# Router products instead of filler products in the opening of an attention and mixture-of-experts kernel

## The diff under test

Unit 0's khat goes from GpSimd to VectorE. The copy of the first state out of PSUM goes from VectorE to ScalarE. The fillers around the two turns of x are left out; router pieces 0 and 1 run behind the first and second turn, and the pieces 2 and 3 at k = 0 of step 0. The loads of the router weights and of turned `w_out` are issued ahead of those of unit 2, and unit 2's values behind piece 2.

```diff
-        ROUTER_AT = {0: (0, 1), 1: (2, 3)}
+        EARLY_ROUTER = (0, 1)
+        ROUTER_AT = {0: (2, 3)}
...
                 if first and k in ROUTER_AT:
-                    if k == 0:
-                        pe.wait_ge(wr_in, 16)
                     for n in ROUTER_AT[k]:
                         pe_router(pe, n)
...
+        def act_first_state(act):
+
+            act.wait_ge(u_ready, 1)
+            for half in range(2):
+                r, e = slice(64 * half, 64 * half + HD), slice(HD * half, HD * (half + 1))
+                ins = act.activation(state[r, :, e], u_b[r, 0:PAIRS * 2 * HD].rearrange("p (a e) -> p a e", a=PAIRS)[:, :, e],
+                                     ACT.Copy)
+            ins.then_inc(state_ready, 1)
...
+        def khat_of(eng, b, c):
+            s = c % 2
+            eng.tensor_tensor(khat[:, s, :, :], unit_at(b, c)[:, :, 1, :], khat[:, s, :, :], ALU.mult)\
+               .then_inc(khat_ready, 1)
...
-                sp.wait_ge(scores_ready, 1)
-                load_unit(sp, 0, 2)
                 sp.dma_start(wr_sb[:, :, :], wr).then_inc(wr_in, 16)
                 sp.wait_ge(zeroed, 1)
                 sp.dma_start(x1_rows[TOKENS:TOKENS + 1, :], zeros[0:1, 0:ROW]).then_inc(zero_row_stored, 16)
                 for n in range(OUT_PIECES):
                     load_turned(n)
+                sp.wait_ge(scores_ready, 1)
+                load_qka(sp, 0, 2)
                 load_piece(2)
+                load_values(sp, 0, 2)
                 load_piece(3)
...
                 act_kt(act, 0, 0, early_tr_b)
+                act_first_state(act)
                 act_piece(act, 0)
...
                 act_xhi(act, 0, 1, early_xt_b)
+                for n in EARLY_ROUTER:
+                    act_router(act, n)
...
                 pe_y(pe, 0, 1, second_y_b, second_masked)
-                keep_warm(4, squares, bank[4])
                 pe_turn_x(pe, 0, 0, early_xt_b)
-                keep_warm(4, squares, bank[4])
+                pe.wait_ge(wr_in, 16)
+                pe_router(pe, EARLY_ROUTER[0])
                 pe_turn_x(pe, 0, 1, early_xt_b)
-                keep_warm(2, squares, bank[4])
+                pe_router(pe, EARLY_ROUTER[1])
...
                 own_qhat(0, 0)
+                khat_of(dve, 0, 0)
                 dve_rest(dve, 0, 1)
...
                 dve.wait_ge(consts_in, 16)
-                dve.wait_ge(zeroed, 3)
-                dve_state(dve, 0, 0)
                 dve_mask(dve, 0, 0)
...
                 pool.wait_ge(zeroed, 3)
-                pool.wait_ge(qka_in[0], 16)
-                pool_hats(pool, 0, 0, q_too=False)
                 pool.wait_ge(qka_in[1], 16)
                 pool_hats(pool, 0, 1, q_too=False)
```

More of the change, by code:

```diff
@@ L885, in qhat_of @@
                .then_inc(qhat_ready, 1)
+        def khat_of(eng, b, c):
+            s = c % 2
+            eng.tensor_tensor(khat[:, s, :, :], unit_at(b, c)[:, :, 1, :], khat[:, s, :, :], ALU.mult)\
+               .then_inc(khat_ready, 1)
         def pool_hats(pool, b, c, q_too=True):
[L889 to L892, removed]
+            pool.wait_ge(decay_done, un(b, c) + 1)
+            khat_of(pool, b, c)
             if q_too:
```

## The program it belongs to

```python
# per batch (4) and head (8): 768 positions, head size 48
for t in range(S):
    state = alpha[:, :, t, :, None] * state + k_t outer v_t
    y[:, :, t] = q_t @ state
x = y as 3072 rows of 384
# gated layer, width 1536
xn = x / sqrt(mean(x*x) + 1e-6) * rms_g
g = xn @ w_gate;  x = (g * sigmoid(g) * (xn @ w_val)) @ w_out
# 8 experts of width 1024, one per row
logits = x @ gate;  e = argmax(logits)
out = softmax(logits)[e] * sigmoid(x @ output_gate)[e] * (relu(x @ w1[e]) @ w2[e])
```

## Where the time went without the edit

| what | us |
|---|---|
| median of 3 runs (lowest, highest) | 869.41 (868.83, 872.48) |
| the profiled execution, its time / its span | 871.99 / 870.2 |
| TensorE busy, of the span | 856.7 (98%) |
| VectorE / ScalarE / GpSimd busy | 527.4 / 325.0 / 281.5 |
| granted clock of TensorE, 0 to 112 us | 1.00 in each stretch |
| TensorE busy from 20.0 to 25.5 us | 5.25 of 5.50 |
| VectorE: first scan of unit 0; one qhat product | 0.41; 0.69 |
| DMA from 15.0 to 16.5 us | 8 GB/s |

### Its profile

The page is one execution under the profiler, slowest core; times in us unless marked ns, Lnnn a source line. Parts: engine busy times, 40 slices in busy tenths (PEclk is TensorE's granted clock), DMA queues, the critical chain, the costliest instruction groups (busy, mean ns, idle before and its releaser), DMA issues.

```text
span 870.2 us, 19304 instructions
## 1 busy us (share of the span) xinstructions
PE 856.7 (98%) x8260; PEld 827.0 (95%) x8260; DVE 527.4 (61%) x1100; ACT 325.0 (37%) x567; POOL 281.5 (32%) x291
## 2 busy tenths in 40 slices
PE   7999999999999999999999999999999999999997
PEld 6799999999999999999999999999999999999997
DVE  6785728456346437428607507649777867768762
ACT  3453313223123213213303312246366646555732
POOL 3362425334315315404504402330233324232301
PEclk9999999999999999999999999999999999999999
DMA  7841212203103102202201000094566757666720
GB/s 267 339 130 46 68 44 75 83 11 101 47 10 110 47 1 84 83 1 76 74 18 38 2 1 28 11 413 144 210 260 273 288 202 306 243 269 239 316 89 23
DMA packets 24567, 110.32 MB, mean 127 GB/s; under 512 B 3528, under 2 KB 12380, under 8 KB 19618
## 3 DMA queue, kind: packets, MB, share of 16 engines
q1 hardware_dynamic: 20370, 98.06, 30.6%
q0 software_dynamic: 3968, 10.84, 3.3%
q10 hardware_dynamic: 144, 0.20, 0.1%
HBM read 99.62 MB, written 10.83 MB: 127 GB/s over the span
## 4 chain that ended last, share of the span: by engine, by line
PE 81%; DMA 1%; issue 1%; DVE 1%; POOL 0%; ACT 0%; POOLq 0%
PE bank L538 28%; PE bank L1337 15%; PE bank L577 14%; PE bank L1294 12%; PE bank L1313 3%; PE bank L421 2%; PE bank L469 1%; PE bank L1274 1%; PE bank L464 1%; DMA rows<-x_rows,row_token 1%; PE bank L429 1%; PE bank L450 1%; PE bank L1322 1%; PE bank L487 1%; PE bank L1260 0%
## 5 line engine op out<-in xcount | busy, mean ns | idle before, releaser
L538 PE MATMUL bank<-xnt_hi,wgv_hi 128*128 128x384 f32 (+1 forms) x648 | 212.4, 328 | 1.2 <-DVE h L844 0.6
L538 PE MATMUL bank<-xnt_hi,wgv_lo 128*128 128x384 f32 (+1 forms) x648 | 206.5, 319 | 0.0
L538 PE MATMUL bank<-xnt_lo,wgv_hi 128*128 128x384 f32 (+1 forms) x648 | 206.1, 318 | 0.0
L928 POOL TENSOR_TENSOR hid_lo<-h,hid_hi 128x384 fp32r<-128x384 f32 (+1 forms) x108 | 104.4, 970 | 291.7 <-ACT hid_hi L651 291.7
L838 DVE TENSOR_TENSOR sig<-bank,sig 128x384 f32<-128x384 f32 (+1 forms) x108 | 54.8, 508 | 171.0 <-ACT sig L655 168.0
L538 PEld LDWEIGHTS bank<-xnt_hi,wgv_hi 128*128 128x128 f32 x648 | 123.0, 190 | 5.5 <-issue 1.2
L538 PEld LDWEIGHTS bank<-xnt_lo,wgv_hi 128*128 128x128 f32 x648 | 123.0, 190 | 0.0
L538 PEld LDWEIGHTS bank<-xnt_hi,wgv_lo 128*128 128x128 f32 x648 | 122.9, 190 | 0.0
L1701 POOL DMA_INDIRECT out<-ey,row_token x31 | 42.2, 1360 | 206.0 <-DVE ey L1619 194.3
L655 ACT ACTIVATE sig<-bank 128x384 f32<-128x384 f32 (+1 forms) x108 | 49.3, 456 | 152.0 <-PE bank L538 151.8
L577 PE MATMUL bank<-wo_hi,hid_hi 128*128 128x400 f32 x288 | 99.7, 346 | 0.4 <-POOL hid_lo L928 0.2
(11 more groups left out here) (208 smaller groups left out, 1586.0 us busy)
## 6 DMA issues: line engine op xcount, KB each, us to landing
w_raw<-w SPq DMA_DIRECT2D x38, 1536.0 KB, 9.2
unit<-qka SPq DMA_DIRECT2D x22, 768.0 KB, 4.4
x_rows<-y SPq DMA_DIRECT2D x24, 192.5 KB, 2.7
vals<-v SPq DMA_DIRECT2D x24, 192.0 KB, 2.8
turned_too<-wo_turned SPq DMA_DIRECT2D x3, 576.0 KB, 7.4
landing<-wg SPq DMA_DIRECT2D x2, 768.0 KB, 10.3
landing<-wv SPq DMA_DIRECT2D x2, 768.0 KB, 10.2
land_d<-wo SPq DMA_DIRECT2D x2, 576.0 KB, 3.9
```

The lines of the kernel that those rows point to most:

```text
L538: mm = pe.matmul(gv_bank(k)[w][:, cols], wp[:, w, k, kc, :], xp[:, h, kc, cols], start=(kc == 0 and n == 0), stop=(kc == KC - 1 and n == 2))
L928: pool.tensor_tensor(hidden(hid_lo, i)[:, k, cols], h32[:, k % 2, cols], hidden(hid_hi, i)[:, k, cols].bitcast(F32), ALU.subtract)\
```

## Timing with the edit

About level: a run takes 0.24% less time than it did.

The changed kernel takes 868.85 us (median of 12 runs, 867.96 to 870.44), against 870.36 us (median of 12) for the kernel before. The ratio is 0.9976, 95% interval [0.9967, 0.9986]: 0.24% or about 2.1 us faster, where 3.1 us were forecast. (The two medians lie 1.5 us apart; the interval of the ratio is 1.2 to 2.9 us.) The median itself lies 0.45 us above the top of the stated range, but the kernel before was measured 0.95 us higher here than in the three runs that the forecast started from. The ratio applied to their 869.41 gives 867.3 us, which is inside the range.

A forecast was written before the change was run, and what follows sets the result against it. TensorE, busy 856.7 of 870.2 us, was taken to set the length. An earlier second turn (1.85 us) plus one router pair (1.4) gave about 3.3, less 0.2 for gaps: from 869.41 to 866.3 us, range 864.8 to 868.4.

The forecast's parts named there:

- late fetches: Opening: turned weights fill the DMA engines early and instruction fetches come late; over 3 us lost, about 871; slower chance 0.04.
- ways to end slower: Unit 2 or instruction fetches late behind early loads, or TensorE's clock falling across new gaps; about 871, slower chance 0.04.
- the router pair: Inside step 0: one of two router pairs leaves TensorE's stream; it takes 1.49 us and displaces about 1.4.
- The second turn of xn on TensorE: At the turns: without fillers it starts near 22.05 instead of 23.89, 1.85 us earlier, khat's 0.4 included.
- The granted clock: TensorE's clock falling from 1.0 across the new gaps was named only as a way to end slower, about 871.
- Moving unit 0's khat to VectorE: At the start: khat costs 0.69 us, unit 1's scan returns to 0.41, unit 1's chain starts about 0.4 us earlier.
- no new wait: Inside step 0: VectorE and ScalarE receive their work earlier too, so none expected; 0.2 us kept back for small gaps.

## Review

### Why the prediction was right in direction and too large

**The main cause: the early loads lengthened a stop of TensorE to 2.8 us, most likely by holding up a fetch of its instructions.** The changed kernel is 0.24% faster (ratio 0.9976 [0.9967, 0.9986]), about 2.1 us, where 3.1 were forecast. In the opening TensorE has a stop that no other engine ends. It grew from 0.75 to 2.80 us. The load order alone, put into the old kernel, made it 2.7 us and the kernel 3.6 us slower (ratio 1.0041 [1.0026, 1.0056]). With the loads held back until about 17 us, the changed kernel's stop was 0.6 us and its gain over before 0.30% (ratio 0.9970 [0.9960, 0.9981]). Over five kernels one packet of the DMA queue named "instruction" moved in windows from 15.75 to 18.25 us, and TensorE went on 2.4 to 2.6 us after the window's start each time. So the load order as the cause of the stop is shown; the fetch is inferred from these distances. What the stop costs is shown in the old kernel. In the changed kernel it is read from traces: with the loads held back its third unit (unit 2) was 2.27 us further ahead, but the medians differ by 0.6 us only (868.24 against 868.85), which the intervals do not resolve. The Trainium skill's page "Runtime: NRT & Kernel Launch", section "Instruction fetch mechanics", says that a sequencer drives a DMA queue of its own to fetch the next 16 KiB block and that the cost of crossing to the next block is "mostly hidden". The packet of 0.02 MB agrees with the block's size; that the cost is hidden doesn't hold here, if the stop of 0.6 to 2.8 us is that fetch. The forecast had named late fetches as one of its ways to end slower, at 0.04 for all of them, although the 0.75 us stop behind nearly idle DMA engines (8 GB/s from 16.5 to 18.0 us, and not from 15.0 to 16.5 as the forecast's table has it) stood in the trace of before. The step that failed is that filling those engines was given no price in the sum. That the total still came close is in part luck: the opening lost 1.36 us where 1.85 were to be won, and two things made up for it in part, the router pair (below) and small gains later on.

**The second turn of xn on TensorE did not come 1.85 us earlier but 1.34 us later.** Three things stood between. The stop held up unit 1's y, so rinv ended at 23.90, not near 21.4. The clock fell to 0.50 behind it. And the second turn does not wait for xn alone: it uses the bank of the first turn and waits for the subtraction `xnt_lo` of unit 0, which VectorE does after xn in 0.55 us. The forecast left that term out. With fillers in between, that wait was hidden. Without them it was 0.72 us in the changed kernel and 1.30 us with the loads held back, where the turn started at 22.50 against the forecast 22.05.

**The granted clock was taken to stay at 1.00, and it fell.** Near 22 to 24 us it was 0.50, and a router piece took 1.50 instead of 0.85 us. Two conditions were seen apart. With all fillers kept and only the stop lengthened it fell to 0.55 from 22 to 24 us; with no wait over 1.3 us behind the start-up and no fillers around the turns (loads held back) it fell to 0.50 from 24 to 26 us. So neither condition needs the other, each seen in one execution, and the fillers seem to have had a use. In the second case its cost on the path is about 0.6 us, an estimate: 0.2 us in the turn (0.68 against 0.49), and about 0.4 ahead of the first value product, which started at 26.41 though the weight split that it needs ended at 25.97 (27.22 and 27.17 before). The Trainium skill's page "TensorE: Matmul & The Clock Gate", section "What's actually happening", names the same two levels, 1.2 and 2.4 GHz. 0.50 and 1.00 agree, and values such as 0.55 fit a stretch that has both.

**Moving unit 0's khat to VectorE was right.** It took 0.68 us (forecast 0.69), the scan beside it went from 1.47 to 0.41, and unit 1's scores started 0.37 us earlier (forecast 0.4).

**The router pair was right in kind and a little too small.** The first value product was 1.36 us late, and unit 2's `ms` on GpSimd, the mark of the stream's progress, 0.48 us early: between them the changed kernel won 1.36 + 0.48, about 1.8 us, where 1.4 was forecast for leaving out one pair. It won 1.9 with the loads held back (product 0.81 early, mark 2.75 early) and 1.9 with the load order of before (1.27 late, 0.58 early). The pair itself takes 1.49; where the rest comes from wasn't measured, and no run left the pair out by itself.

**That no new wait would follow inside step 0 was right.** Up to 90 us the waits of the changed kernel within the step are one of 0.4 and one of 0.3 us, which were 0.3 each before, and a third one of 0.3 us is gone.

What stays open: the trace shows 0.48 to 0.63 us gained by the third and fourth unit, 0.93 by the last one and 1.6 us over the span, while the runs give 2.1 us. The interval, 1.2 to 2.9 us, holds the span's 1.6, but each kernel's stop was seen in one execution only. Executions of one kernel also differ late in the kernel: the granted clock fell twice between 550 and 630 us in the traces of both kernels (0.93 and 0.83 in stretches of 10 us before), and only once where the loads were held back, whose span was 5.6 us shorter than before although its last unit was 3.5 us ahead. So the spans of single traces say less than the medians. Moving khat and the first state's copy was not tried by itself.

### What to carry to other kernels

A lull of the DMA engines can matter to something the program doesn't list. Before filling it, look for instruction packets and for stops of an engine put down to "issue" just behind it, and see how many bytes will be queued ahead at that time. A filler product may cover a wait on another engine's work, and the clock fell here where fillers were left out: take one out only after naming what the next instruction waits for without it.

### What the runs showed of the hardware that was not expected

- A packet of 0.02 MB of the instruction queue moved in the window from 16.25 us in the kernel before, as the loads ran out, and in those from 18.00 and 18.25 us with the early loads queued, about 2 us late. TensorE went on 2.4 to 2.6 us after the window's start.
- A stop of 2.7 us with fillers behind it was followed by a clock of 0.55 to 0.60 over four microseconds; a stop of 0.75 us with the same fillers was followed by none of that. Without fillers around the turns the clock fell although no wait behind the start-up was over 1.3 us.
- A VectorE scan took 1.47 us beside a GpSimd product and 0.41 without one, while a VectorE qhat product beside a GpSimd khat product stayed at 0.69.
